# Second layer's result with token blocks stationary and output weights moving, stored by rows

**Profiler page.** One profiled execution on the slowest core, in us unless ns is written; L12 is line 12 of the kernel. 1 busy time (PEld: TensorE's weight loads), 2 busy tenths in 40 slices (PEclk: granted clock), 3 DMA queues, 4 the chain that ended last, 5 costly groups with the idle time before them and its releaser, 6 DMA issues.

```text
span 477.2 us, 8589 instructions
## 1 busy us (share of the span) xinstructions
PE 456.2 (96%) x3448; PEld 373.0 (78%) x3450; DVE 227.5 (48%) x432; ACT 179.1 (38%) x371; POOL 57.2 (12%) x92
## 2 busy tenths in 40 slices
PE   8698879999999999999999999999999999999996
PEld 4487877888787888878888888888888888888884
DVE  5878478687474645545555552222322222322222
ACT  6655545354344323255454552222322222322222
POOL 4444146223101111000000000000000000000000
PEclk9989889999999999999999999999999999999999
DMA  7846133315220200002332000000100000100001
GB/s 230 267 143 196 39 94 117 107 63 176 60 59 14 71 3 0 1 14 75 114 95 80 1 0 1 1 0 2 38 17 1 0 1 0 56 0 0 1 1 55
DMA packets 13319, 26.16 MB, mean 55 GB/s; under 512 B 1760, under 2 KB 6688, under 8 KB 13280
## 3 DMA queue, kind: packets, MB, share of 16 engines
q1 hardware_dynamic: 12832, 25.47, 17.1%
q10 hardware_dynamic: 448, 0.15, 0.1%
HBM read 23.65 MB, written 1.97 MB: 54 GB/s over the span
## 4 chain that ended last, share of the span: by engine, by line
PE 85%; DVE 5%; issue 4%; ACT 3%; POOL 2%; ACTq 0%; POOLq 0%; DVEq 0%
PE front L1024 53%; PE early_pair L1072 6%; PE early_pair L1074 6%; PE early_pair L1073 6%; PE middle L1080 3%; PE middle L1081 3%; PE middle L986 2%; PE late_pair L971 1%; PE late_pair L991 1%; PE middle L1012 1%; DVE hid L816 1%; PE late_pair L1000 1%; DVE x_lo L772 1%; ACT hid_hi L545 0%; DVE hid L807 0%
## 5 line engine op out<-in xcount | busy, mean ns | idle before, releaser
L1024 PE MATMUL front<-x_hi,gv_split 128*128 128x512 f32 (+1 forms) x770 | 244.0, 384 | 7.4 <-DVE x_lo L772 3.6
L1024 PE MATMUL front<-x_lo,gv_split 128*128 128x512 f32 (+1 forms) x462 | 174.4, 379 | 0.0
L1024 PEld LDWEIGHTS front<-x_hi,gv_split 128*128 128x128 f32 x770 | 144.2, 191 | 36.3 <-issue 5.6
L545 ACT ACTIVATE hid_hi<-hid 128x512 fp32r<-128x512 f32 (+1 forms) x77 | 46.6, 605 | 152.1 <-DVE hid L820 90.5
L1024 PEld LDWEIGHTS front<-x_lo,gv_split 128*128 128x128 f32 x462 | 88.6, 192 | 15.3
L820 DVE TENSOR_TENSOR hid<-hid,front 128x512 f32<-128x512 f32 x48 | 33.0, 687 | 135.0 <-PE front L1024 135.0
L538 ACT ACTIVATE hid<-front 128x512 f32<-128x512 f32 (+1 forms) x77 | 43.5, 565 | 104.2 <-PE front L1024 104.1
L827 DVE TENSOR_TENSOR hid_lo<-hid,hid_hi 128x512 fp32r<-128x512 f32 (+1 forms) x77 | 51.2, 666 | 42.3 <-ACT hid_hi L545 41.5
L1072 PE MATMUL early_pair<-hid_hi,wo_split 128*128 128x512 f32 (+1 forms) x154 | 58.7, 381 | 0.3 <-DVE hid_lo L827 0.3
L1073 PE MATMUL early_pair<-hid_lo,wo_split 128*128 128x512 f32 (+1 forms) x154 | 58.3, 378 | 0.0
L1074 PE MATMUL early_pair<-hid_hi,wo_split 128*128 128x512 f32 (+1 forms) x154 | 58.3, 378 | 0.0
(11 more groups left out here) (118 smaller groups left out, 364.2 us busy)
## 6 DMA issues: line engine op xcount, KB each, us to landing
gv_raw<-wgv SPq DMA_DIRECT2D x24, 384.0 KB, 3.1
kv_sb<-kv SPq DMA_DIRECT2D x12, 328.0 KB, 4.7
qk_sb<-qk SPq DMA_DIRECT2D x24, 160.0 KB
wo_raw<-wo SPq DMA_DIRECT2D x24, 160.0 KB, 3.1
gate<-og SPq DMA_DIRECT2D x12, 160.0 KB, 3.2
outT<-y_out SPq DMA_DIRECT2D x6, 256.0 KB, 2.0
outT<-y_tail SPq DMA_DIRECT2D x3, 128.0 KB, 2.3
fi_row<-fi_in SPq DMA_DIRECT2D x1, 160.0 KB, 3.4
```

The costliest lines, as they stand in the source:

```text
L545: nc.scalar.activation(hid_hi[j][:, 0:size], hid[j][:, 0:size], ACT.Copy).then_inc(hi_done, 1)
L1024: mm = pe.matmul(ps[:, 0:size], lhsT, moving, start=(i == 0), stop=(i == len(passes) - 1))
```

**Starting point.**

| what | before |
|---|---|
| time, median of 3 runs | 478.69 us (478.05 to 479.76) |
| the profiled execution's own time | 478.97 us |
| its span | 477.2 us |
| TensorE busy (matmul) | 456.2 us, 96% |
| TensorE weight loads | 373.0 us, 78% |
| weight loads of the result products, mean of one | 189 ns |
| VectorE, ScalarE busy | 227.5 us, 48%; 179.1 us, 38% |
| granted TensorE clock, mean | 0.989 of full |

**Reference program.**

```python
# layer 1: rms norm, silu gate; layer 2:
gate = 1.0 / (1.0 + np.exp(-(x @ w_gate)))     # 1536x320 @ 320x1536
val = x @ w_val
return (gate * val @ w_out).astype(np.float32) # 1536x1536 @ 1536x320
```

**Change tried.** In the second layer the hidden tile's 128-token pieces become the stationary operand and the 320 columns of output weights the moving one. Each unit has, for each of four token pieces, three products of 320 columns: twelve in place of eight of 512. They go to four banks (5, 6, 7 and 2) in place of banks 2 to 4. The first four products wait for the high half alone. At a block's end ScalarE and VectorE copy two banks each, and four stores write 128 rows of 320 numbers each. The low weights are made in one operation in place of two. The first layer is as before.

```diff
+        rows_ps = [bank[5], bank[6], bank[7], bank[2]]
...
             def store(n):
-                for m, (src, s, count) in enumerate(((y_out[0][:], out0_ready, n + 1), (y_out[1][:], out1_ready, n + 1),
-                                                     (y_tail[0:R], tail_done, B0 + n + 1))):
-                    sp.wait_ge(s, count)
-                    sp.dma_start(outT[P * m:P * m + src.shape[0], bass.ts(n, TB)], src).then_inc(y_stored, 16)
+                for t in range(TOKENS):
+                    sp.wait_ge(out_ready[t], n + 1)
+                    sp.dma_start(out[bass.ts(TOKENS * n + t, P)], y_out[t][:]).then_inc(y_stored, 16)
...
             def move_part1(n):
-                act.wait_ge(bank_done[0], B0 + n + 1)
-                need(act, y_stored, 16 * 3 * n)
-                nc.scalar.activation(y_out[0][:], y_ps[0][:], ACT.Copy).then_inc(out0_ready, 1)
-                act.wait_ge(out_done, ENDS[B0 + n])
-                act.wait_ge(tail_done, B0 + n)
-                nc.scalar.activation(swap[0:R], y_ps[2][R:P], ACT.Copy).then_inc(swap_done, 2)
+                need(act, y_stored, 16 * TOKENS * n)
+                for t in (0, 2):
+                    act.wait_ge(rows_done[t], n + 1)
+                    nc.scalar.activation(y_out[t][:], rows_ps[t][:, 0:DM], ACT.Copy).then_inc(out_ready[t], 1)
...
             def move_part1(n):
-                dve.wait_ge(bank_done[1], B0 + n + 1)
-                need(dve, y_stored, 16 * 3 * n)
-                nc.vector.tensor_copy(y_out[1][:], y_ps[1][:]).then_inc(out1_ready, 1)
-                dve.wait_ge(swap_done, 2 * (B0 + n) + 2)
-                dve.wait_ge(y_moved, 3 * B0)
-                nc.vector.tensor_tensor(y_tail[0:R], y_ps[2][0:R], swap[0:R], ALU.add).then_inc(tail_done, 1)
+                need(dve, y_stored, 16 * TOKENS * n)
+                for t in (1, 3):
+                    if t < TOKENS - 1:
+                        dve.wait_ge(rows_done[t], n + 1)
+                    else:
+                        dve.wait_ge(out_done, ENDS[B0 + n])
+                    nc.vector.tensor_copy(y_out[t][:], rows_ps[t][:, 0:DM]).then_inc(out_ready[t], 1)
...
+            def row_products(u):
+                _, b, f, _, _ = UNIT_LIST[u]
+                w, hi, lo = wo[1][f], hid_hi[u % 2], hid_lo[u % 2]
+                w_hi, w_lo = w[:, 0:DM], w[:, DM:2 * DM]
+                first, last = f == 0, f == NF - 1
...
+                def high(t):
...
+                    part = hi[:, bass.ts(t, P)]
+                    pe.matmul(rows_ps[t][:, 0:DM], part, w_hi, start=first, stop=False)
+                    pe.matmul(rows_ps[t][:, 0:DM], part, w_lo, start=False, stop=False)
+
+                def low(t):
+                    mm = pe.matmul(rows_ps[t][:, 0:DM], lo[:, bass.ts(t, P)], w_hi, start=False, stop=last)
+                    if last and t < TOKENS - 1:
+                        mm.then_inc(rows_done[t], 1)
+                    return mm
+
+                pe.wait_ge(hi_done, u + 1)
+                high(0)
+                high(1)
+                pe.wait_ge(lo_done, u + 1)
+                low(0)
+                low(1)
+                high(2)
+                low(2)
+                high(3)
+                low(3).then_inc(out_done, 1)
...
-                if u > 0:
+                if u > PART1:
+                    row_products(u - 1)
+                elif u > 0:
                     result_products(u - 1)
...
-            result_products(UNITS - 1)
+            row_products(UNITS - 1)
```

More of the change, by code:

```diff
@@ L38 @@
 READY = 2
+TOKENS = TB // P
 SPLIT = 5
@@ L112, with build @@
 WO_UNIT = [-1, -1] + [u for n in range(2, 2 * NF) for u in range(UNITS) if n in weight_steps(u)[1]]
-def build(nc, qk1, kv1, og, fi_in, gains, const, eye, masks, wgv1, wo1, wgv2, wo2, outT):
+def build(nc, qk1, kv1, og, fi_in, gains, const, eye, masks, wgv1, wo1, wgv2, wo2, out):
     with ExitStack() as ctx:
@@ L187, in build @@
         wo[1] += [sb(f"wo2_split{f}", [P, 2 * DM], F32R) for f in range(NF)]
-        y_out = [sb(f"y_out{m}", [P, TB]) for m in range(2)]
+        y_out = [sb(f"y_out{t}", [P, DM]) for t in range(TOKENS)]
         own_rows = lambda b: slice(L * b, L * b + L)
@@ L234, in build @@
         bank_done = [sem(f"bank_done{m}") for m in range(2)]
+        rows_done = [sem(f"rows_done{t}") for t in range(TOKENS - 1)]
+        out_ready = [sem(f"out_ready{t}") for t in range(TOKENS)]
         arg_done, s_done, exp_done, p_done, att_out, comb_part, comb_done = (
@@ L247, in build @@
             sem(n) for n in ("gv_rounded", "gv_ready", "wo_rounded", "wo_ready"))
-        yhi_done, swap_done, tail_done, y_moved, out0_ready, out1_ready = (
-            sem(n) for n in ("yhi_done", "swap_done", "tail_done", "y_moved", "out0_ready", "out1_ready"))
+        yhi_done, swap_done, tail_done, y_moved = (sem(n) for n in ("yhi_done", "swap_done", "tail_done", "y_moved"))
         block = ctx.enter_context(nc.Block())
@@ L322, in _ @@
                 store(n)
-            sp.wait_ge(y_stored, 16 * 3 * (B1 - B0))
+            sp.wait_ge(y_stored, 16 * TOKENS * (B1 - B0))
         @block.gpsimd
@@ L794, in rest_wo @@
             def rest_wo(n):
-                w, raw = wo[n // NF][n % NF], wo_raw[n % RAWS]
+                w, raw = wo[1][n - NF], wo_raw[n % RAWS]
                 dve.wait_ge(wo_rounded, n + 1)
-                nc.vector.tensor_tensor(w[:, DM:DM + R], raw[:, 2 * P:DM], w[:, 2 * P:DM].bitcast(F32),
-                                        ALU.subtract)
-                nc.vector.tensor_tensor(w[:, DM + R:2 * DM], raw[:, 0:2 * P], w[:, 0:2 * P].bitcast(F32),
+                nc.vector.tensor_tensor(w[:, DM:2 * DM], raw[:], w[:, 0:DM].bitcast(F32),
                                         ALU.subtract).then_inc(wo_ready, 1)
@@ L1053, in result_products @@
                     pe.wait_ge(comb_done, READY)
-                elif f == 0 and 0 < b <= B0:
+                elif f == 0 and b > 0:
                     free = ((y_moved, 3 * b - 2), (y_moved, 3 * b - 1), (tail_done, b))
-                elif f == 0 and b > B0:
-                    free = ((out0_ready, b - B0), (out1_ready, b - B0), (tail_done, b))
                 if part == 0 and b == 0:
                     pe.wait_ge(wo_ready, f + 1)
-                if part == 1 and f == 0:
-                    pe.wait_ge(wo_ready, 2 * NF)
                 pe.wait_ge(lo_done, u + 1)
@@ L1082, in result_products @@
                 mm.then_inc(out_done, 1)
+            def row_products(u):
[3 more added lines that the diff above has]
+                first, last = f == 0, f == NF - 1
+                if b == B0 and first:
+                    pe.wait_ge(wo_ready, 2 * NF)
+                    pe.wait_ge(xlo_done, CH)
+                    pe.wait_ge(comb_done, CH)
+                def high(t):
+                    if b == B0 and first and t == TOKENS - 1:
+                        pe.wait_ge(y_moved, 3 * B0 - 2)
+                    if b > B0 and first:
+                        pe.wait_ge(out_ready[t], b - B0)
+                    part = hi[:, bass.ts(t, P)]
[16 more added lines that the diff above has]
+                low(3).then_inc(out_done, 1)
             pe.wait_ge(setup_pool, 1)
@@ L1191 @@
         args.append(nc.dram_tensor(name, a.shape, mybir.dt.from_np(a.dtype), kind="ExternalInput").ap())
-    args.append(nc.dram_tensor("outT", (DM, B * S), F32, kind="ExternalOutput").ap())
+    args.append(nc.dram_tensor("out", (B * S, DM), F32, kind="ExternalOutput").ap())
     build(nc, *args)
     r = run_bass_kernel_spmd(nc, [arrays], core_ids=[0])
-    y = r.results[0]["outT"].reshape(DM, CH, B, L)
-    return np.ascontiguousarray(y.transpose(2, 1, 3, 0)).reshape(B * S, DM)
+    y = r.results[0]["out"].reshape(CH, B, L, DM)
+    return np.ascontiguousarray(y.transpose(1, 0, 2, 3)).reshape(B * S, DM)
```

**Effect.** Faster: a run takes 0.83% less time than it did.

The changed kernel took 476.00 us (median of 7 runs, 473.51 to 476.42), the kernel before beside it 478.53 us (median of 7, 477.08 to 481.70). The ratio is 0.9917, with a 95% interval of 0.9893 to 0.9942: faster by 4.0 us, 2.8 to 5.1 us by the interval. The two medians alone lie 2.5 us apart; single runs of either kernel scatter by 0.6 to 1%.

The account below looks back on a forecast made before the run. The prediction took TensorE as the bound where the change acts. It summed 2.9 us over 36 units and 1.2 us at the end to about 4.1 us off 478.69 us: 474.6 us, range 473.2 to 476.6 us.

Parts of the forecast that it names:

- The bound: Second layer's steady state: TensorE runs units without idle time, vector and scalar engines finish well ahead; only its time counts.
- The price of 320 columns: Second layer's result products: about 0.148 us each, twelve 1.78 us against eight at 1.86 us, 0.08 us a unit.
- The fixed cost of four more products: In each second-layer unit: four more products eat part of what 256 fewer columns save; net 0.08 us a unit.
- The end: From the last unit to the last store's issue: issued near 473.3 us instead of 474.53 us, about 1.2 us gained.
- The early start of the last unit: Last unit: first four products need only the high half, so most of the 0.31 us wait goes.
- The chain of swap and sum: Between last product (472.71 us) and last store (474.53 us): swap and sum go, one copy under 0.69 us replaces them.
- The queue of four stores: Kernel's end: four stores queue on SyncE at 0.47 us each, first ready near 472.0 us, last issued near 473.3 us.
- The rival, weight loads that do not hide: Second layer's result products: 0.19 us loads not hidden behind 320 columns, twelve products 2.28 us, kernel about 493 us.

**Why the prediction was right.**

Main cause: the second layer's units follow one another on TensorE without idle time, and each streams 3840 columns of result products in place of 4096. The twelve products took 1.76 us where the eight took 1.86 us, and the unit was 0.087 us shorter, about 3 us of the measured 4.0 us. With the twelve products widened back to 4096 columns, and all else of the change kept, the kernel took 0.998 of the time before (0.995 to 1.001), with 1.86 us of products in a unit; with the old eight products cut to 3840 columns (the last 32 tokens of each block left out) it took 0.992 (0.988 to 0.996), with 1.75 us of products. What the number of products costs, no run shows by itself: the twelve also have another form than the eight.

- **The bound.** That TensorE is the bound there and that other engines' work does not count held: the unit shrank by what its result products shrank, less 0.01 to 0.02 us that the gate and value products behind them took more.
- **The price of 320 columns.** It was set between two measured spacings, 0.12 us for 256 columns and 0.2325 us for 512, at 0.148 us; measured 0.1467 us. The unit was forecast 0.08 us shorter, and was 0.087 us. In part this is luck: the two spacings come from different stretches. The first is from the first layer; the second is from the second layer, where the old products ran 6 ns slower than the same products in the first layer (0.2267 us, shown in the last section). A line through the first layer's two spacings, both at a granted clock of 1.00, gives 0.1467 us at 320 columns (an estimate), which is what the new products take.
- **The fixed cost of four more products**, which was to eat part of the saving, does not show in the sum: at 3840 columns, twelve products take 1.76 us and eight 1.75 us; at 4096 both take 1.86 us. That does not make it small. The forecast's two points imply 7 to 8 ns a product; the first layer's two spacings give 0.1067 us for 256 columns and leave 13 ns a product, 0.05 us for four (an estimate). The old eight lost about as much to their slower pace in the second layer, 1.86 us against 1.81 us in the first, and the new twelve, by that line, lose nothing to it. So two effects that the forecast had not told apart cancel, by the spacings read; no run varies the number alone.
- **The end: 1.2 us forecast, 1.56 us measured** over the last two units, of which 0.1 us is the ordinary saving of the last but one unit. The forecast's sum ran up to the issue of the last store, and so far it held: from the first product of the last but one unit that issue came after 5.89 us before (468.64 to 474.53 us) and after 4.67 us with the change (464.73 to 469.4 us), 1.2 us less, 1.1 us without the ordinary saving. The other 0.3 us lie behind the issue, which the forecast took as unchanged: from there to the span's end 2.64 us passed before, 2.3 us after. The last store is another one there (128 rows of 320 numbers for 64 rows of 512); no run isolates it.
- **The early start of the last unit** was forecast to save most of the 0.31 us that TensorE sat idle for the low half. It saved 0.5 us: from the first product of the last but one unit to the last product's start 4.07 us passed before and 3.47 us after, 0.1 us of it the ordinary saving. The four products that need the high half alone, 0.59 us, now run while VectorE makes the low half, and putting them behind it again moved the last product by 0.59 us. The idle time had understated the wait. By the starts of TensorE's products in the kernel before, with 0.23 us as their usual distance, it cost 0.47 us (the waiting product started at 470.97 us), and the next distance was 0.1 us longer as well:

```profile
470.27 0.39 PE L1081 MATMUL middle<-hid_lo,wo_split 128*128 128x512 f32 x1
...
471.31 0.40 PE L1073 MATMUL early_pair<-hid_lo,wo_split 128*128 128x512 f32 x1
```

- **The chain of swap and sum** was worth 0.55 us by the run that left it out of the old end. That is more than half of the 0.95 us by which the time from the last product's start to the span's end fell (4.46 to 3.51 us).
- **The queue of four stores** binds, as forecast: the last copy ends at 469.03 us, but the last store is issued at 469.4 us, because four issues in a row fill 1.80 us from 468.04 us. Before, the last store went 0.03 us after its data.
- **The rival, weight loads that do not hide** behind 320 columns (0.19 us a product, 2.28 us for twelve), did not come: the twelve took 1.76 us. Loads last longer than the spacing of the products, yet they overlap one another. Weight loads of the changed kernel, from its timeline:

```profile
459.45 0.19 PEld L1098 LDWEIGHTS late_pair<-wo_split,hid_hi 128*128 128x128 f32 x1
459.60 0.19 PEld L1099 LDWEIGHTS late_pair<-wo_split,hid_hi 128*128 128x128 f32 x1
459.74 0.19 PEld L1102 LDWEIGHTS middle<-wo_split,hid_lo 128*128 128x128 f32 x1
```

The three start 0.15 us apart and last 0.19 us each. In the Trainium skill, the page "TensorE: Matmul & The Clock Gate", section "LDWEIGHTS (loading the stationary operand)", prices a load at its columns over 1.2 GHz; an estimate by it is 107 ns for 128 columns, which would fit below the spacings of 0.12 and 0.147 us. The trace shows 188 ns a load as recorded, and does not tell how much of that holds up the next.

The units and the end, 2.95 us and 1.56 us, add to 4.5 us in the profiled pair; the timed runs give 4.0 us (2.8 to 5.1). The forecast sum was 4.1 us. By its median, 476.00 us, the changed kernel lies 1.4 us above the forecast 474.6 us and 0.6 us inside the upper end of its range; single runs of it range over 2.9 us.

**What to carry to other kernels.**

Where TensorE is busy throughout and its products have some hundreds of columns, first count the columns that they stream: 256 fewer made 0.10 us a unit here, in either form. Turning the operands round pays where it streams fewer (here twelve times 320 in place of eight times 512, because 320 output features fill two and a half groups of 128, and half of the eighth product was low half by low weights, which the new form does without). Then put a price on each product more: find a stretch of the same trace where short products already run, and read their spacing, not their durations or those of their loads. Take the long products' spacing from a stretch of the same pace; here two effects of about 0.05 us a unit cancelled (an estimate), and the sum came out right without either being seen. And order the last unit's products so that those whose operand is ready first go first; here it cost nothing between units (5.43 us either way) and shortened the end by 0.6 us.

**What was not expected of the hardware.**

The same 512-column products, with the same operand shapes and a granted clock of 1.00, are spaced differently in the two layers. Timeline of the kernel before, TensorE, in the first layer:

```profile
264.64 0.39 PE L1072 MATMUL early_pair<-hid_hi,wo_split 128*128 128x512 f32 x1
...
266.22 0.39 PE L1081 MATMUL middle<-hid_lo,wo_split 128*128 128x512 f32 x1
266.45 0.39 PE L1024 MATMUL front<-x_hi,gv_split 128*128 128x512 f32 x1
...
270.08 0.39 PE L1072 MATMUL early_pair<-hid_hi,wo_split 128*128 128x512 f32 x1
```

The eight take 1.81 us there, and the unit's 24 products 5.44 us, 0.2267 us each; in the second layer a result product cost 0.2325 us and the unit 5.52 us. After the change the result products are spaced at 0.147 us, but the gate products behind them still at about 0.23 us. Had the old result products run at the first layer's pace, eight would have taken 1.81 us, and the change would have gained about half as much in a unit (an estimate). What makes the second layer's products slower stays open; no run here isolates it.

In its section "Back-to-back issue gap", the same page of the Trainium skill gives N/2.4 + 2.5 ns for an isolated gap; an estimate by it is 136 ns at 320 columns. The rows here differ: 147 ns after the change, and 120 ns against 109 ns by that rule at 256 columns. For these products the measured spacings decide.
